# Attention by tiles of two groups, with twelve transposes in three banks

### What is the reference?

```python
def attn(q, k, v):                  # (4, 8, 576, 64) each
    scores = q @ k.T / 8 + slopes[head] * -(|i - j|)   # 0 <= i - j < 128, else -1e9
    p = exp(scores - max); p = p / (sum(p) + 1e-9)
    return p @ v                    # rows: 2304 tokens x 512
h = x @ w_in                        # 512 x 2048
g = where(h >= 1, h, where(h <= -1, 0, (h + 1) ** 2 / 4))
x = g @ w_out                       # 2048 x 512
# then: tokens with x @ w_skip > 0 go through one of 8 experts, the others pass
```

### Which lines change?

One turn of the attention loop now covers a tile, both groups. TensorE does the scores of tile i (two groups), the product with the values of tile i - 2 (two groups), and then the twelve transposes of tile i - 1 in one line into three banks of 512 columns. The third of these, bank 3, is one of the two in which the scores of even groups stand. ScalarE copies the first bank, VectorE the second; the third is copied by ScalarE for even tiles and VectorE for odd ones, at the start of the next turn. VectorE copies the mixed values once a tile. The diff, cut where it only renames or repeats:

```diff
@@ -28,7 +28,8 @@
 HG = H // 2
 PAIRS = HG // 2
 NG = 2 * NT
-T_BACK, PV_BACK, MIX_BACK = 3, 4, 5
+T_BACK, V_BACK = 1, 2
+REST = 2
 PZ = 4
 VR = 4
 HQ = P // 2
@@ -171,7 +172,7 @@
         A_KEEP = A_W + 8 * CHUNK
         k_sb, _, place = at("k_sb", [P, BLOCKS + N // HQ, KD, HQ], F32, A_KEEP)
         bias_late, _, place = at("bias_late", [P, 2, H, KW], F32, place)
-        probsT, _, place = at("probsT", [P, 2, PAIRS, KB * P], F32, place)
+        probsT, _, place = at("probsT", [P, 2 * PAIRS * KB * P], F32, place)
         assert place <= A_W + 16 * CHUNK
         bias_start, _, place = at("bias_start", [P, 1, H, KW], F32, A_G)
         assert place == A_GS + 2 * 4 * CT
@@ -238,7 +239,7 @@
         HB, ACC = bank[0:2], bank[2:5]
-        SCORES, TURN, MIXED = (bank[0:2], bank[2:4]), bank[4:6], bank[6:8]
+        SCORES, TURN, MIXED = (bank[2:4], bank[0:2]), (bank[4], bank[5], bank[3]), bank[6:8]
         TURNED = bank[5:8]
         LOGITS = TURNED[0][:, 0:TPC * (E + 1)]
...
@@ -275,7 +276,15 @@
 
         def stage(i, lag):
 
-            return i - lag if 0 <= i - lag < NG else None
+            return i - lag if 0 <= i - lag < NT else None
+
+        def turned_bank(u, i, eng):
+
+            if i < REST:
+                after(eng, s["pv_done"], QUADS * (2 * u - 1 + i))
+            else:
+                after(eng, s["pv_done"], QUADS * 2 * u)
+            return probsT[:, DM * i:DM * i + DM], TURN[i][:, :]
 
         DOUBLES = (1, 2, 4)
         BIAS_AFTER = {2 + len(DOUBLES) * i + n: (SEAM + i, n) for i in range(2) for n in range(len(DOUBLES))}
@@ -590,21 +599,29 @@
                 nc.scalar.activation(p, p, ACT.Exp, bias=nmax[:, g % PZ, h:h + 1], scale=-1.0,
                                      accum_out=sums[:, g % PZ, h, 0:1]).then_inc(s["exp_done"], 1)
 
-            def turned_out(g):
-
-                act.wait_ge(s["pt_done"], 2 * g + 1)
-
-                after(act, s["pv_done"], QUADS * (g - 1))
-                nc.scalar.activation(probsT[:, g % 2, 0], TURN[0][:, 0:KB * P], ACT.Copy).then_inc(s["pt_act"], 1)
+            def turned_first(u):
+
+                act.wait_ge(s["pt_done"], (REST + 1) * u + 1)
+                out, turned = turned_bank(u, 0, act)
+                nc.scalar.activation(out, turned, ACT.Copy).then_inc(s["pt_first"], 1)
+
+            def turned_rest(u):
+
+                act.wait_ge(s["pt_done"], (REST + 1) * (u + 1))
+                out, turned = turned_bank(u, REST, act)
+                nc.scalar.activation(out, turned, ACT.Copy).then_inc(s["pt_rest"], 1)
 
             def attention(i):
 
-                g, turned = stage(i, 0), stage(i, T_BACK)
-                for h in range(HG):
-                    if g is not None:
-                        exps(g, h)
-                    if h == 0 and turned is not None:
-                        turned_out(turned)
+                t, turned, rest = stage(i, 0), stage(i, T_BACK), stage(i, T_BACK + 1)
+                if rest is not None and rest % 2 == 0:
+                    turned_rest(rest)
+                for half in range(2):
+                    for h in range(HG):
+                        if t is not None:
+                            exps(2 * t + half, h)
+                        if half == 1 and h == 0 and turned is not None:
+                            turned_first(turned)
 
             def split_upper(c, half):
 
@@ -668,14 +685,15 @@
                 h = DOUBLES[n]
                 after(act, s["bias_act"], n)
                 nc.scalar.activation(bias(0, h, 2 * h), bias(0, 0, h), ACT.Copy, scale=2.0 ** -h).then_inc(s["bias_act"], 1)
-            for i in range(NG):
-                if i == NG - 12:
+            for i in range(NT):
+                if i == NT - 6:
                     act.wait_ge(s["list_written"], 16)
                 attention(i)
+            turned_rest(NT - 2)
             for f in range(BEGUN):
                 square(0, f)
-                if f < T_BACK:
-                    turned_out(NG - T_BACK + f)
+                if f == 1:
+                    turned_first(NT - 1)
                 if f == BEGUN - 1:
                     w_upper(WOVEN[f][0])
                 g_upper(0, f)
@@ -759,7 +777,8 @@
                 t, hh = g // 2, HG * (g % 2) + h
                 if h == 0:
                     dve.wait_ge(s["scores_done"], QUADS * (g + 1))
-                    after(dve, s["pt_done"], 2 * (g - PZ + 1))
+                    if g >= PZ:
+                        dve.wait_ge(s["pt_done"], (REST + 1) * ((g - PZ) // 2) + REST + g % 2)
                 if g == 0 and h == 0:
                     dve.wait_ge(s["base_first"], 16)
                 if g == 2 and h == 0:
@@ -788,32 +807,40 @@
                 link("den_step", 2 * g + 1, nc.vector.tensor_reduce(rsum[:, z, :], sums[:, z, :, :], AX, ALU.add))
                 nc.vector.reciprocal(rden[:, z, :], rsum[:, z, :]).then_inc(s["den_step"], 1)
 
-            def turned_out(g):
-
-                dve.wait_ge(s["pt_done"], 2 * g + 2)
-
-                after(dve, s["pv_done"], QUADS * (g - 1))
-                nc.vector.tensor_copy(probsT[:, g % 2, 1], TURN[1][:, 0:KB * P]).then_inc(s["pt_dve"], 1)
-
-            def mixed_out(g):
-
-                t, half = g // 2, g % 2
-                dve.wait_ge(s["pv_done"], QUADS * (g + 1))
-                nc.vector.tensor_copy(xt_all[:, t, PAIRS * half:PAIRS * half + PAIRS, :],
-                                      both[:, :].rearrange("p (m n) -> p m n", m=2)[:, :, 0:P]).then_inc(s["xt_copied"], 1)
+            def turned_second(u):
+
+                dve.wait_ge(s["pt_done"], (REST + 1) * u + 2)
+                out, turned = turned_bank(u, 1, dve)
+                nc.vector.tensor_copy(out, turned).then_inc(s["pt_second"], 1)
+
+            def turned_rest(u):
+
+                dve.wait_ge(s["pt_done"], (REST + 1) * (u + 1))
+                out, turned = turned_bank(u, REST, dve)
+                nc.vector.tensor_copy(out, turned).then_inc(s["pt_rest"], 1)
+
+            def mixed_out(t):
+
+                dve.wait_ge(s["pv_done"], QUADS * 2 * (t + 1))
+                nc.vector.tensor_copy(xt_all[:, t, :, :].rearrange("p (z m) n -> p m z n", z=2),
+                                      both[:, :].rearrange("p (m z n) -> p m z n", m=2, n=P)[:, :, 0:2, :]).then_inc(s["xt_copied"], 2)
 
             def attention(i):
 
-                g, done, turned, mixed = (stage(i, lag) for lag in (0, 1, T_BACK, MIX_BACK))
+                t, before, mixed, turned, rest = (stage(i, lag) for lag in (0, 1, V_BACK, T_BACK, T_BACK + 1))
+                if rest is not None and rest % 2 == 1:
+                    turned_rest(rest)
+                for h in range(HG):
+                    if h == PAIRS and before is not None:
+                        denominators(2 * before + 1)
+                    shift(2 * t, h)
+                for h in range(HG):
+                    shift(2 * t + 1, h)
                 if mixed is not None:
                     mixed_out(mixed)
-                if g is not None:
-                    for h in range(HG):
-                        shift(g, h)
-                if done is not None:
-                    denominators(done)
+                denominators(2 * t)
                 if turned is not None:
-                    turned_out(turned)
+                    turned_second(turned)
 
             def split_lower(c, half):
                 dve.wait_ge(s["xt_split_h"], 2 * c + half + 1)
@@ -948,20 +975,22 @@
                     split_lower(c + 1, 0)
                     split_lower(c + 1, 1)
 
-            for i in range(NG):
-                if i == 2 * SEAM:
+            for i in range(NT):
+                if i == SEAM:
                     dve.wait_ge(s["cst_rest"], 16)
                     nc.vector.tensor_copy(upper[:, :], cst[:, P:2 * P]).then_inc(s["const_done"], 1)
                 attention(i)
-            mixed_out(NG - MIX_BACK)
             denominators(NG - 1)
             for f in range(BEGUN):
                 clip(0, f)
-                if f < T_BACK:
-                    turned_out(NG - T_BACK + f)
-                    greater(0, f)
-                mixed_out(NG - PV_BACK + f)
-            greater(0, BEGUN - 1)
+                greater(0, f)
+                if f == 0:
+                    mixed_out(NT - 2)
+                if f == 1:
+                    turned_second(NT - 1)
+                    turned_rest(NT - 1)
+                if f == 2:
+                    mixed_out(NT - 1)
             for b in WOVEN[BEGUN - 1]:
                 w_lower(b)
             dve.wait_ge(s["rest_in"], 32)
@@ -1115,6 +1144,8 @@
                     pe.wait_ge(s[f"qk_in{t % QK}"], 32 * (t // QK + 1))
 
                 after(pe, s["shifted"], HG * (g - 1))
+                if half == 0:
+                    after(pe, s["pt_rest"], t - T_BACK)
                 for m in range(PAIRS):
                     for qh in range(2):
                         for r in range(2):
@@ -1124,33 +1155,41 @@
```

(67 more changed lines are left out.)

### Where does the old version spend its time?

The page is one execution under the profiler, slowest core; times in us unless marked ns, Lnnn a source line. Parts: engine busy times, 40 slices in busy tenths (PEclk is TensorE's granted clock), DMA queues, the critical chain, the costliest instruction groups (busy, mean ns, idle before and its releaser), DMA issues.

```text
span 504.2 us, 11505 instructions
## 1 busy us (share of the span) xinstructions
PE 492.6 (98%) x4029; PEld 434.3 (86%) x4029; DVE 351.6 (70%) x1041; ACT 215.9 (43%) x580; POOL 221.4 (44%) x292
## 2 busy tenths in 40 slices
PE   6999999999999999999999999999999999999995
PEld 4777777988998999989999899998899998999984
DVE  4999998536633788745888448884478864588843
ACT  6999998646524222333222342223422233322232
POOL 4989998843321233324333343333423332433333
PEclk8999999999999999999999999999999999999999
DMA  8477774930001200021000210002010002100021
GB/s 281 142 219 229 254 242 164 334 128 0 1 1 45 81 1 1 1 63 63 0 0 0 63 63 0 0 0 63 0 62 0 0 0 63 64 1 1 0 64 66
DMA packets 19692, 34.79 MB, mean 69 GB/s; under 512 B 2736, under 2 KB 4272, under 8 KB 19648
## 3 DMA queue, kind: packets, MB, share of 16 engines
q1 hardware_dynamic: 18304, 33.51, 20.3%
q10 hardware_dynamic: 832, 0.62, 0.4%
q0 software_dynamic: 512, 0.08, 0.1%
HBM read 25.47 MB, written 8.74 MB: 68 GB/s over the span
## 4 chain that ended last, share of the span: by engine, by line
PE 96%; DMA 1%; DVE 1%; issue 1%; POOL 0%; ACTq 0%; ACT 0%; DVEq 0%
PE bank L1103 14%; PE bank L1105 13%; PE bank L1104 13%; PE bank L1205 13%; PE bank L1206 13%; PE bank L1204 13%; PE both L1158 6%; PE bank L1134 6%; PE bank L1123 4%; DMA k_sb<-in_k 1%; POOL probs L444 0%; DVE both L983 0%; ACTq L311 0%; PE both L1235 0%; DVE probs L776 0%
## 5 line engine op out<-in xcount | busy, mean ns | idle before, releaser
L497 POOL TENSOR_TENSOR g_hl<-g_tmp,g_hl 128x384 fp32r<-128x384 f32 x96 | 118.8, 1238 | 260.3 <-ACT g_hl L642 246.4
L636 ACT ACTIVATE g_tmp<-g_tmp 128x384 f32<-128x384 f32 x96 | 50.3, 524 | 209.9 <-DVE g_tmp L921 209.9
L1103 PE MATMUL bank<-xt_h,win_h 128*128 128x384 f32 x384 | 130.0, 339 | 0.4 <-issue 0.4
L1105 PE MATMUL bank<-xt_h,win_l 128*128 128x384 f32 x384 | 129.5, 337 | 0.0
L1104 PE MATMUL bank<-xt_l,win_h 128*128 128x384 f32 x384 | 128.9, 336 | 0.0
L1206 PE MATMUL bank<-wout_h,g_hl 128*128 128x512 f32 x288 | 113.6, 395 | 0.0
L1205 PE MATMUL bank<-wout_l,g_hl 128*128 128x512 f32 x288 | 113.5, 394 | 0.0
L1204 PE MATMUL bank<-wout_h,g_hl 128*128 128x512 f32 x288 | 112.6, 391 | 0.0
L921 DVE TENSOR_SCALAR g_tmp<-bank 128x384 f32<-128x384 f32 x96 | 53.0, 552 | 72.1 <-PE bank L1105 71.2
L832 DVE CUSTOM_DVE_ANT_0 both<-x_rows_sb,gates 128x512 f32<-128x512 f32 x90 | 96.7, 1116 | 0.0
L926 DVE TENSOR_TENSOR g_tmp<-bank,g_tmp 128x384 f32<-128x384 f32 x96 | 53.5, 558 | 50.7 <-ACT g_tmp L636 50.7
(11 more groups left out here) (83 smaller groups left out, 449.2 us busy)
## 6 DMA issues: line engine op xcount, KB each, us to landing
v_sb<-in_v SPq DMA_DIRECT2D x18, 256.0 KB, 3.0
q_sb<-in_q SPq DMA_DIRECT2D x17, 256.0 KB, 3.8
k_sb<-in_k SPq DMA_DIRECT2D x16, 256.0 KB, 4.2
x_rows<-x_rows_sb SPq DMA_DIRECT2D x5, 769.5 KB, 5.3
out<-x_rows_sb SPq DMA_DIRECT2D x5, 768.0 KB, 3.6
gates<-in_gs_rows SPq DMA_DIRECT2D x3, 768.0 KB, 4.2
win_raw<-in_w_in SPq DMA_DIRECT2D x8, 256.0 KB, 4.4
wout_raw<-in_w_out SPq DMA_DIRECT2D x8, 256.0 KB, 3.5
```

Source lines behind the costliest of these rows:

```text
L497: nc.gpsimd.tensor_tensor(g_hl[:, f % 4, 1, :], g_tmp[:, f % 2, :], g_hl[:, f % 4, 0, :].bitcast(F32), ALU.subtract).then_inc(s["g_lo"], 1)
L1103: pe.matmul(dst, ah, bh, start=(i == 0), stop=False)
L1105: last = pe.matmul(dst, al, bh, start=False, stop=end)
```

### How long did it take before?

| what | value |
|---|---|
| time, median of 3 (lowest to highest) | 508.24 us (506.79 to 508.68) |
| the profiled execution's own time | 505.85 us |
| its span | 504.2 us |
| PE, DVE, ACT, POOL busy, share of the span | 98%, 70%, 43%, 44% |
| the same from 40 to 55 us, in attention, us of 15 | 15.00, 14.53, 14.49, 14.39 |
| PE in the chain that ended last | 96% |

### What happened to the run time?

Run time went up by 5.1%.

| | before | after |
|---|---|---|
| time, median of 5 (lowest to highest) | 508.24 us (506.79 to 509.49) | 533.64 us (532.94 to 533.98) |
| ratio, 95% interval | | 1.051 (1.049 to 1.053) |
| the profiled execution's own time, its span | 505.85 us, 504.2 us | 533.98 us, 532.3 us |
| PE, DVE, ACT, POOL busy | 98%, 70%, 43%, 44% | 94%, 66%, 40%, 42% |

The change is slower by 25.4 us, or 5%. The two profiled executions differ by 28.1 us in their spans, and the whole of it stands there when attention ends: the first product of the dense stage starts at 88.62 us before and at 117.67 us after, 29.05 us later. Some 1.4 us come back in the woven steps: the first second product starts at 103.14 us before and 130.82 us after.

A forecast was written before the change was run, and what follows sets the result against it. The prediction took attention to be bounded by a ring through the shared bank's last copy: mean lap 5.7 us, 1.1 us above 4.58, in some sixteen tiles, 18 us more, so 526 us, range 517 to 533.

The forecast's parts named there:

- The main cause: Attention: even scores wait for the copy of the last transposes, 18 us more over some sixteen tiles; slower by over 0.5%: 0.88.
- the queue behind which the copy stands: Attention: the last copy stands in its engine's queue behind almost all of the tile's work, on ScalarE or VectorE.
- the ring: Attention: a tile's scores, shifts, ScalarE's exponentials or VectorE's work, last copy, then next scores; mean 5.7 us against 4.58.
- The step that failed: Attention: length of a lap, about 5.95 us through ScalarE's copy and 5.5 through VectorE's, mean 5.7 us.
- ScalarE's ring: Attention: scores 0.83 us, first shift 0.35, eight exponentials 3.6, two copies about 0.55 each, hand-overs 0.1: about 5.95 us.
- The base: Attention before the change: a balanced pipeline, a tile of two groups about 4.58 us, some 81 us for eighteen.
- What was saved: Attention: one mixed copy and half a turned copy a tile less on VectorE, perhaps 0.2 us a tile of fixed cost.
- The other side of the forecast: Attention: copies run earlier, the wait is met, VectorE's 0.2 us saved per tile shows, 504.6 us; faster by over 0.5%: 0.07.

### Why was the prediction right in kind and too low in size?

The forecast was 526 us, with a range of 517 to 533; the 533.64 us measured lie 0.6 us above it.

**The main cause, as forecast.** The change took 25.4 us more (508.24 to 533.64) because the scores of a tile's even group had to wait until the last transposes of the loop before had been copied out of a bank that both use, and that copy ran as the last work of the lap on ScalarE or VectorE. TensorE waited 21.6 us for these copies, 16 times. With only the shared bank moved to the odd group's scores, the excess fell from 25.4 to 7.2 us; with the third bank in the free halves of the mixed banks it fell to 8.6 us, with the same lumps of a tile and the same copies. So 17 to 18 us of the 25 hang on who waits for that bank, with the lower clock (below) that came with the wait. With ScalarE's copy alone moved ahead of the last two exponentials the excess was 19.2 us: the queue behind which the copy stands is part of the ring (from a tile's scores, by way of the copy, to the next tile's), as the prediction had it.

**Why there must be a wait.** The even scores overwrite columns of a bank that a copy still reads. The Trainium skill's page "PSUM — Partial Sum Buffer", section "PSUM bank collisions raise a hardware error", says to guard PSUM with semaphores by bank and quadrant and not by address. No run here leaves the wait out, so none shows what would come of it. What the runs show is the price of such a guard: 0.2 to 0.9 us a tile at the odd scores, mostly 1.3 to 1.6 us at the even ones.

**The step that failed: the length of the ring.** The prediction put a lap, from the start of one tile's scores to the next tile's, at 5.7 us, the mean of 5.95 (ScalarE's copy) and 5.5 (VectorE's), and gave 0.1 us for all hand-overs between engines. Measured, the plain laps are 6.34 and 6.07, mean 6.20. The parts of the work were near: exponentials 0.445 us each, ScalarE's copy 0.58 us (0.55 forecast), eight shifts at 0.28 us. The hand-overs were not. From the start of the scores to the first shift there are 1.18 us (54.17 to 55.35) and not the 0.83 us of the scores' record; from the end of the last copy (53.45 + 0.58) to the scores 0.14 us. These two make 0.49 us a lap, and the prediction had 0.1 on ScalarE's ring and nothing on VectorE's. The mean lap came out 0.5 us short, about 8 us over sixteen laps. So the end of a matmul's record was not the moment at which its reader started. The trace of before showed it already, in a place where VectorE did wait for scores: they start at 83.89 us and their first shift at 85.07, also 1.18 us later.

```profile
83.89 0.88 PE L1123 MATMUL bank<-k_sb,q_sb 64*64 64x192 f32 x16
...
85.07 0.36 DVE L776 CUSTOM_DVE_ANT_0 probs<-bank,bias_late 128x192 f32<-128x192 f32 x1 [0.47 <-PE bank L1123]
```

**Not foreseen: the clock.** In the change's profile four laps had a granted clock of 0.76 to 0.78 and took about 1 us more each; before, the clock was 1.00 from 15 us on. With sixteen extra products a tile in the idle time, whose results nobody reads, fourteen laps from 24 to 111 us kept 1.00 and took 87.0 us instead of 90.2. That kernel took 24.8 us more than the one before, where the change took 25.4, too near to set the size closer than about 3 us. The Trainium skill's page "TensorE: Matmul & The Clock Gate", "Part 1: The HAM clock gate", says that idleness throttles this clock and activity releases it. The traces agree as far as they go: three of the change's fourteen laps from 23 us on, with an idle time in each, fell to 0.76 or 0.77, and none did when most of that time was filled.

**Not foreseen: the start.** The prediction had no term for the first tiles. The third tile's scores started 3.6 us later than before (15.84 against 12.29 us), and only 0.8 us of this is a wait for a copy.

**The base.** 4.58 us a tile was taken from a good stretch; the mean before is 4.74. This made the forecast of the excess 0.16 us a lap, 2.6 us in sixteen, too high, and by luck hid part of the miss; so did the 1.4 us that came back in the woven steps.

**What was saved** by the longer and fewer copies does not show: VectorE idled. The other side of the forecast, 504.6 us with the wait met in time, did not happen: the wait is met in none of the sixteen laps.

**What stays open.** With the bank shared with the odd group's scores, or the third bank in the mixed banks, the kernel is still 7.2 or 8.6 us over the one before. The traces say where this lies. In both, the third tile's scores start at 15.0 us instead of 12.29, as they now stand behind the transposes of both groups of the first tile. From the fourth tile on, fourteen laps with the bank at the odd scores have a mean of 5.10 us instead of 4.74, 5.0 us in all, and in them TensorE waits 6.4 us for the last copies: that part is the shared bank again. With the third bank in the mixed banks the mean is 5.22 us, 6.7 us in all, and TensorE waits 4.6 us for GpSimd's scaling and 3.2 us for the mixed copy, the latter by that edit. That the coarser order causes the late start and the waits for GpSimd is argued from the order of the work; no run tests it.

### What carries over to other kernels?

When a buffer is shared by the last product of one turn of a loop and the first of the next, trace the ring through it before counting saved instructions: add up from the first work of a turn to the copy that frees the buffer, in the order of the queue of the engine that copies, with the hand-overs from measured starts. If a buffer has to be shared, share it with work that can wait while the other engines already have something to do; here that exchange gave back 18 of 25 us with the same work. Copies that release the next turn go in their queue as soon as their input is there, not after the tile's last piece of work; for ScalarE's copies alone that gave back 6 us.

### What did the runs show of the hardware that was not expected?

Where TensorE waits once a lap, its clock fell to the lower level, 1.2 GHz, in some laps and not in others of the same make. In the lap from 66.59 to 73.86 us, which began after a wait of 1.59 us, the granted clock was 0.77, and 0.50 from 68.6 to 70.0 us. There 31 of the 32 score products took 2.79 us, and the last came later; in the laps on both sides, at 1.00, all 32 took 1.53 us.

```profile
66.59 2.79 PE L1154 MATMUL bank<-k_sb,q_sb 64*64 64x192 f32 x31 [1.59 <-ACT probsT L612]
```

Sixteen extra products a lap, 1.06 us, cost nothing that can be seen, as they lay in the wait.
